# Logits in an array of their own, the overflow test of layer 2 moved into the gap between the layers, filler products 12/24 to 4/32, and a third of the one-hot table on ScalarE

## The diff under test

The logit columns move from `x_dram` into an array `l_dram` (2304 x 8), zeroed at the start. For each expert of layer 1 POOL issues two more scatters, of the logits, ahead of the result's; the last expert's logits are computed ahead of its result. Layer 2 reads `l_dram` by one transfer with 288 bytes in a run, where there were two with 32. The overflow of layer 2 is tested behind `place(L2)`, no longer behind the last store, and POOL alone waits for the last stores. The fillers ahead of `place(L2)` go from 24 to 32, those within it from 12 to 4. The last six of the 18 one-hot tiles come from ACT, as relu(1 - (lane - lo)^2), a Square and a Relu for each.

```diff
-    WCOL = D + E
-    XW = D + 2 * E
+    WCOL = D
+    XW = D + E
+    l_dram = nc.dram_tensor("l_dram", (N, E), F32).ap()
@@ sync
-                sp.wait_ge(y_out[w], 16 * (L2.results // 2))
+                sp.wait_ge(yl_out[w], 16 * (L2.results // 2))
             overflow.run(L1, overflow_weights)
-            for a in range(NT // J):
-                sp.dma_start(lgd[:, a * J:(a + 1) * J, :], token_rows(x_dram)[:, a, :, D:WCOL]).then_inc(lgd_in, 16)
+            sp.dma_start(lgd[:].rearrange("p (a j) e -> p a (j e)", j=J),
+                         l_dram.rearrange("(a p j) e -> p a (j e)", p=P, j=J)).then_inc(lgd_in, 16)
             store_weights(2)
+            overflow.run(L2, overflow_weights)
             second_weights(L2)
...
-            overflow.run(L2, overflow_weights)
@@ gpsimd
+            def scatter_logits(e):
+                pool.wait_ge(yl_sb, L1.nt * (e + 1))
+                for t, (s, n) in enumerate(L1.tiles[e]):
+                    r = e * L1.nt + t
+                    G.indirect_dma_start(
+                        out=l_dram, out_offset=bass.IndirectOffsetOnAxis(ap=L1.rows_of[0:n, r:r + 1], axis=0),
+                        in_=yl[r % 2][0:n, :], in_offset=None,
+                        bounds_check=N - 1, oob_is_err=False).then_inc(yl_out[r % 2], 16)
...
-                    pool.wait_ge(known, 2)
+                    overflow.run(L2, overflow_rows)
...
+                    if L is L1:
+                        scatter_logits(e)
                     scatter(L, e)
...
-                overflow.run(L, overflow_rows)
+                if L is L1:
+                    overflow.run(L1, overflow_rows)
+            for w in range(2):
+                pool.wait_ge(y_out[w], 16 * (LAST // 2))
@@ scalar
+            def hot_third(n):
+                first = 2 * NT // 3
+                act.wait_ge(lo_sb, n)
+                for t in range(first, NT):
+                    i = t - first
+                    before = (n - 1) * (NT - first) + i
+                    if before >= 2:
+                        act.wait_ge(hot_act, before - 1)
+                    A.activation(dist[i % 2][:], lane[:], ACT.Square, bias=nlo[:, i:i + 1]).then_inc(dist_sb, 1)
+                    if i >= 1:
+                        near(t - 1, before - 1, (i - 1) % 2)
+                near(NT - 1, before, i % 2)
+            def near(t, before, u):
+                act.wait_ge(dist_sb, before + 1)
+                A.activation(hot[:, t, :], dist[u][:], ACT.Relu, bias=ones[:, 0:1], scale=-1.0).then_inc(hot_act, 1)
...
+            hot_third(1)
...
+            hot_third(2)
@@ vector
+                V.tensor_scalar(nlo[:], lo[:, 2 * NT // 3:NT], -1.0, None, ALU.mult).then_inc(lo_sb, 1)
...
-                for c in range(3):
+                for c in range(2):
...
-            result(E - 1)
             result_logits(E - 1)
-            for w in range(2):
-                dve.wait_ge(y_out[w], 16 * (L2.results // 2))
+            result(E - 1)
             overflow.run(L1, overflow_math)
...
+            overflow.run(L2, overflow_math)
             for half in range(2):
                 features(L2, 0, half)
...
-            for w in range(2):
-                dve.wait_ge(y_out[w], 16 * (LAST // 2))
-            overflow.run(L2, overflow_math)
@@ tensor
-                keep_warm(Y[0], 12)
+                keep_warm(Y[0], 12 if L is L1 else 4)
...
+                    if t == 2 * NT // 3:
+                        pe.wait_ge(hot_act, n * NT // 3)
...
-            keep_warm(TR[0], 24)
+            keep_warm(TR[0], 32)
             place(L2)
+            overflow.run(L2, overflow_products)
...
-            overflow.run(L2, overflow_products)
```

More of the change, by code:

```diff
@@ L69, in build @@
     x_dram = nc.dram_tensor("x_dram", (N + 1, XW), F32).ap()
+    l_dram = nc.dram_tensor("l_dram", (N, E), F32).ap()
     L1.source, L2.source = x_dram, x_dram
     L1.target, L2.target = x_dram, out
-    L1.width, L2.width = D + E, D
     def up32(n):
@@ L109, in build @@
     assert 3 * L1.nt * XW * 4 <= 2 * ROWS
-    yrow = [at(f"yrow{u}", YROW + u * XW * 4, [P, XW]) for u in range(2)]
+    yrow = [at(f"yrow{u}", YROW + u * D * 4, [P, D]) for u in range(2)]
     hs = [at(f"hs{u}", HS + u * L1.n * 4, [P, L1.n]) for u in range(2)]
@@ L140, in build @@
     assert XA + NT * XW * 4 <= R0 and ATT + 2 * NT * NH * 4 <= PS and 4 * KV >= 2 * W and 4 * KV + NT * NH * GH * 4 <= 3 * W
[L143 to L146, removed]
+    ov_w1, ov_w2 = at("ov_w1", 6 * W, [P, KC, F]), at("ov_w2", 7 * W, [P, FC, D])
+    ov_xt = at("ov_xt", R0, [P, KC, BLOCK])
+    ov_ht = at("ov_ht", R0 + KC * BLOCK * 4, [P, FC, BLOCK])
+    ov_rows = at("ov_rows", R0 + (KC + FC) * BLOCK * 4, [OP, OT, XW])
+    ov_yt = at("ov_yt", R0 + (KC + FC) * BLOCK * 4 + OT * XW * 4, [P, KC, OP])
     ov_scaled = at("ov_scaled", HS, [OP, D])
-    ov_ht = at("ov_ht", R1 + ROWS, [P, FC, BLOCK])
     zero = at("zero", HS, [P, D])
-    assert 2 * W + KC * BLOCK * 4 <= R1 - R0 and FC * BLOCK * 4 <= ROWS and D * 4 <= SM - HS
-    assert OT * XW * 4 + KC * OP * 4 <= ROWS
+    assert (KC + FC) * BLOCK * 4 + OT * XW * 4 + KC * OP * 4 <= R1 - R0 and D * 4 <= SM - HS
     hot = at("hot", SM, [P, NT, P], F32R)
@@ L180, in build @@
     mx, mn = const("mx", [NT]), const("mn", [NT])
-    lgb, lgd = const("lgb", [NT, E]), lg[:, :, 0:E]
+    lgb, lgd = const("lgb", [NT, E]), const("lgd", [NT, E])
+    yl = [const(f"yl{u}", [E]) for u in range(2)]
     sh, ex = const("sh", [NT, E]), const("ex", [NT, E])
@@ L185, in build @@
     rs, high, lo, se = const("rs", [NT]), const("high", [NT]), const("lo", [NT]), const("se", [NT])
+    nlo, dist = const("nlo", [NT // 3]), [const(f"dist{u}", [P]) for u in range(2)]
     hk = const("hk", [L2.nt, NT])
@@ L237, in build @@
         cleared = sem("cleared")
+        lo_sb, dist_sb, hot_act = sem("lo_sb"), sem("dist_sb"), sem("hot_act")
         turn_sb, gslot_sb = sem("turn_sb"), sem("gslot_sb")
@@ L249, in build @@
         y_done, y_sb, y_out = sem("y_done"), sem("y_sb"), two("y_out")
+        yl_sb, yl_out, ov_lout = sem("yl_sb"), two("yl_out"), sem("ov_lout")
         lgb_sb, lgd_in = sem("lgb_sb"), sem("lgd_in")
@@ L406, in _ @@
             G.memset(xa[:, NT - 1, 0:D], 0.0)
+            G.memset(ex[:], 0.0)
             G.iota(lane[:], [[1, P]], base=0, channel_multiplier=0, allow_small_or_imprecise_dtypes=True)
@@ L425, in _ @@
             pool.dma_start(x_dram[N:N + 1, :], xa[0:1, NT - 1, :]).then_inc(spare_out, 16)
+            pool.dma_start(l_dram.rearrange("(a p j) e -> p a (j e)", p=P, j=J),
+                           ex[:].rearrange("p (a j) e -> p a (j e)", j=J)).then_inc(spare_out, 16)
             for _ in range(OT):
@@ L456, in overflow_rows @@
                 G.sem_inc(held, 1)
+                if L is L1:
+                    for t in range(OT):
+                        G.indirect_dma_start(
+                            out=l_dram, out_offset=bass.IndirectOffsetOnAxis(ap=ov_rows_of[:, t:t + 1], axis=0),
+                            in_=yl[t][0:OP, :], in_offset=None,
+                            bounds_check=N - 1, oob_is_err=False).then_inc(ov_lout, 16)
+                    pool.wait_ge(ov_lout, (n + 1) * (16 * OT))
+                    G.sem_inc(held, 1)
                 for t in range(OT):
@@ L459, in overflow_rows @@
                         out=L.target, out_offset=bass.IndirectOffsetOnAxis(ap=ov_rows_of[:, t:t + 1], axis=0),
-                        in_=yrow[t][0:OP, 0:L.width], in_offset=None,
+                        in_=yrow[t][0:OP, 0:D], in_offset=None,
                         bounds_check=N - 1, oob_is_err=False).then_inc(ov_out, 16)
@@ L474, in scatter @@
                     r = L.results + col
-                    pool.wait_ge(y_sb, r + 1)
+                    pool.wait_ge(y_sb, L1.nt * (e + 1) if L is L1 else r + 1)
                     G.indirect_dma_start(
                         out=L.target, out_offset=bass.IndirectOffsetOnAxis(ap=L.rows_of[0:n, col:col + 1], axis=0),
-                        in_=yrow[r % 2][0:n, 0:L.width], in_offset=None,
+                        in_=yrow[r % 2][0:n, 0:D], in_offset=None,
                         bounds_check=N - 1, oob_is_err=False).then_inc(y_out[r % 2], 16)
@@ L484, in _ @@
                     pool.wait_ge(x_out, 16 * NCH)
-                    pool.wait_ge(spare_out, 16)
+                    pool.wait_ge(spare_out, 32)
+                else:
+                    for w in range(2):
+                        pool.wait_ge(y_out[w], 16 * (L2.results // 2))
                 pool.wait_ge(w_out, 16 * (NT // J) * (1 if L is L1 else 2))
@@ L637, in features @@
                     A.copy(xth[:, i * k:(i + 1) * k, 0:L.sizes[e]], turned_ps(L, e, i)).then_inc(xt_hi, 1)
+            def hot_third(n):
[13 more added lines that the diff above has]
+                A.activation(hot[:, t, :], dist[u][:], ACT.Relu, bias=ones[:, 0:1], scale=-1.0).then_inc(hot_act, 1)
             def exps(n):
                 act.wait_ge(shifted, n)
```

(36 more changed lines are left out.)

## The program it belongs to

```python
kv = einsum('bhsd,bhse->bhde', k, v);  o = einsum('bhsd,bhde->bhse', q, kv)
x  = o / sqrt(mean(o*o) + 1e-6) * g_norm            # 2304 x 512
# layer 1, rows with x @ w_skip > 0
e  = argmax(x @ w_gate);  x = x + prob[e] * (relu(x @ w1[e]) @ w2[e])
# layer 2, the first 576 rows of each expert
e  = argmax(x @ w_gate2); out = prob[e] * (relu(x @ w1b[e]) @ w2b[e])
```

## The kernel as it stood

| | |
|---|---|
| device time, median of 3 (lowest, highest) | 579.34 us (576.54, 579.76) |
| profiled execution, its own time / its span | 579.63 us / 577.9 us |
| busy share PE, DVE, ACT, POOL | 94%, 55%, 48%, 28% |
| layer 1 experts, 106.2 to 270.0 us | PE busy 162.8 of 163.8, granted clock 1.00, POOL busy 68.8 |
| layer 2 experts, 308 to 540 us | PE busy 232.0 of 232.0, granted clock 1.00 |
| the gap, 274.0 to 284.0 / 284.0 to 296.5 / 296.5 to 308.0 us | granted clock 0.83 / 0.73 / 0.85 |
| in the gap, 277 to 279 / 281 to 282.6 / 288 to 292 / 294 to 300.7 us | granted clock 0.50 / 1.00 / 0.50 / 1.00 |
| layer 1: the three one-hot operations on DVE | 92.44 to 95.13 us |
| layer 1: products of the last third of the table | 95.18 to 96.13 us |
| one activation on ACT over 128 x 144 (`ex`) / 128 x 192 (`ht`) | 0.32 / 0.37 us |
| first gather of layer 2 issued / its first product | 297.30 / 303.42 us |

### Its profile

How to read it: one execution, slowest core, us unless ns; L and a number is a source line. 1 busy time by engine, 2 the same in 40 slices (tenths; PEclk the granted TensorE clock), 3 DMA queues, 4 the chain that set the end, 5 groups by cost and what they waited for, 6 DMA issues and landing times.

```text
span 577.9 us, 10238 instructions
## 1 busy us (share of the span) xinstructions
PE 544.4 (94%) x4000; PEld 486.4 (84%) x4001; DVE 320.3 (55%) x661; ACT 276.2 (48%) x597; POOL 163.9 (28%) x163
## 2 busy tenths in 40 slices
PE   7689999999999999997689999999999999999993
PEld 7678779899999999997679889898987979797881
DVE  0114999868868877886345635355353627355410
ACT  1018962667757766863004635255353536354420
POOL 6002662353363264324130020130402113130101
PEclk9798998999999999999888999999999999999998
DMA  8995332797567576720129752735645361420000
GB/s 278 396 410 198 154 130 77 241 398 283 209 231 252 201 277 218 252 81 21 25 59 338 293 201 64 251 121 167 221 146 186 121 251 50 168 55 19 14 19 13
DMA packets 46805, 102.43 MB, mean 177 GB/s; under 512 B 11531, under 2 KB 11531, under 8 KB 46752
## 3 DMA queue, kind: packets, MB, share of 16 engines
q1 hardware_dynamic: 39328, 86.23, 41.6%
q0 software_dynamic: 5536, 15.41, 8.3%
q10 hardware_dynamic: 1888, 0.07, 0.2%
HBM read 89.70 MB, written 13.51 MB: 179 GB/s over the span
## 4 chain that ended last, share of the span: by engine, by line
PE 82%; DVE 8%; DMA 4%; issue 2%; ACT 1%; SPq 1%; POOL 0%; POOLq 0%; DVEq 0%
PE bank L1189 8%; PE bank L1157 8%; PE bank L1191 8%; PE bank L1190 8%; PE bank L1139 8%; PE bank L1144 7%; PE bank L1143 7%; PE bank L1145 7%; PE bank L1120 4%; PE bank L1159 3%; PE bank L1141 3%; PE bank L1174 3%; PE bank L1024 3%; DMA vin<-in_v 3%; PE bank L1067 2%
## 5 line engine op out<-in xcount | busy, mean ns | idle before, releaser
L909 DVE TENSOR_TENSOR w2l<-w2raw,w2h 128x512 fp32r<-128x512 f32 x128 | 88.4, 690 | 64.4 <-ACT w2h L609 61.8
L476 POOL DMA_INDIRECT out_rows<-yrow,rows_of x24 | 25.5, 1063 | 212.5 <-ACT yrow L672 198.4
L1143 PE MATMUL bank<-xt,w1h 128*128 128x352 f32 (+6 forms) x256 | 79.5, 311 | 0.0
L1144 PE MATMUL bank<-xt,w1h 128*128 128x352 f32 (+6 forms) x256 | 79.5, 311 | 0.0
L1145 PE MATMUL bank<-xt,w1l 128*128 128x352 f32 (+6 forms) x256 | 79.3, 310 | 0.0
L609 ACT CAST w2h<-w2raw 128x512 fp32r<-128x512 f32 x128 | 78.4, 613 | 0.0
L1189 PE MATMUL bank<-w2h,ht 128*128 128x512 f32 (+6 forms) x192 | 77.1, 401 | 0.0
L1190 PE MATMUL bank<-w2l,ht 128*128 128x512 f32 (+6 forms) x192 | 75.7, 394 | 0.0
L1191 PE MATMUL bank<-w2h,ht 128*128 128x512 f32 (+6 forms) x192 | 75.6, 394 | 0.0
L1157 PE MATMUL bank<-ht,w2h 128*128 128x384 f32 (+5 forms) x256 | 69.3, 353 | 0.6 <-DVE yt L930 0.6
L1139 PE MATMUL bank<-xt,w1h 128*128 128x384 f32 (+5 forms) x256 | 68.6, 351 | 0.3 <-DVE xt L961 0.3
(11 more groups left out here) (140 smaller groups left out, 987.3 us busy)
## 6 DMA issues: line engine op xcount, KB each, us to landing
w1raw<-in_moe_w SPq DMA_DIRECT2D x16, 2048.0 KB, 9.4
w2raw<-in_moe_w SPq DMA_DIRECT2D x16, 2048.0 KB, 9.3
x_dram<-xa SPq DMA_DIRECT2D x6, 792.0 KB, 3.3
qin<-in_q SPq DMA_DIRECT2D x4, 1152.0 KB, 14.6
kin<-in_k SPq DMA_DIRECT2D x3, 1152.0 KB, 17.7
vin<-in_v SPq DMA_DIRECT2D x3, 1152.0 KB, 18.6
kin<-in_k SPq DMA_DIRECT2D x2, 576.0 KB, 5.6
vin<-in_v SPq DMA_DIRECT2D x2, 576.0 KB, 6.8
```

The source lines that it names most:

```text
L909: V.tensor_tensor(w2l[:, f, :], w2raw[g % 2][:, f, :], w2h[:, f, :].bitcast(F32), ALU.subtract)\
L1143: T.matmul(ps, w1h[:, c, cols], xth[:, c, 0:n], start=(c == 0), stop=False)
L1144: T.matmul(ps, w1h[:, c, cols], xtl[:, c, 0:n], start=False, stop=False)
```

## Expected

PE was taken to bound both layers' experts at full clock, so time moves only in the gap, layer 1's placing and the end: -2.5 - 2.3 + 0.4 - 1.2 = -5.6 us, so 573.7 us, range 570 to 577.5.

## Timing with the edit

Change in run time: +2.4%.

The changed kernel takes 592.71 us (median of 6, 587.71 to 594.35), the one before beside it 578.41 us (median of 6, 576.54 to 581.04): a ratio of 1.0236 with a 95% interval of 1.0188 to 1.0285; the profiled execution took 594.35 us, its span is 592.7 us. The profiled execution is the slowest of the six. The kernel is slower by about 14 us where 5.6 us less were forecast.

What follows compares the result with a forecast made beforehand.

Steps and rivals of the forecast that it cites:

- the scatters that POOL gains fall into idle time: Both layers' experts: PE is busy at full clock, POOL's added scatters use its idle time, so the change adds nothing there.
- Logits earlier: Gap between the layers: last logits 0.7 us earlier, one read-back transfer with longer runs saves about 1.8 us; together -2.5 us.
- Placing in the gap: Gap: with four fillers and ACT making 12 activations at 0.3 us each, the last six products end near 293.3 us; -2.3 us.
- With four fillers the table decides: Gap's placing: DVE's one-hot table, ready at 292.36 us, rather than the fillers, sets when PE's products start.
- The 32 fillers ahead of the gap's placing: Gap: they end near 284.4 us against counts near 283.9, cost about 0.5 us, and keeping PE's clock up returns about as much.
- ACT's third in layer 1: Layer 1's placing: fillers stay, and ACT's third of the one-hot table comes about 0.4 us later than DVE's; +0.4 us.
- The end: End of the kernel: dropping the overflow branches behind the last store's landing gives -1.2 us.
- Layer 2 unchanged: Layer 2's experts: PE is busy throughout at full clock and the change adds nothing to it there.
- strongest way to the other side: Activations of 0.75 us with waits: layer 1 loses 5.5 us, kernel about 582 us; no own chance, slower overall 0.05.

## Looking back

### Why the prediction was wrong

**The main cause: two small scatters ahead of the gather.** For each expert of layer 1 the change has POOL issue two scatters of logits ahead of the result's two, and the gather of the rows for a later expert stands behind them. The prediction said that "the scatters that POOL gains fall into idle time". POOL was idle for more than half of layer 1's experts (95 of 164 us), but not at that point: its work there hangs on the expert's result, and PE on the gather. It is a loop: a gather lands, PE transposes its rows and returns the result of the expert before, DVE finishes that result, POOL issues its scatters and then the next gather. Before, this took 19.55 us (13.35 us from the transposes at 157.46 to the last gather's issue at 170.81, and 6.20 to land), and PE's own work for an expert 19.8 to 21.7 us. In the five rounds that became longer, the rows had been there 1.4, 1.5, 0.8, 0.6 and 0.05 us ahead of their transposes before the change: that was all the reserve, and two scatters take 3.0 us (170.40 to 173.40). The loop grew to 22.2 us and became the pace. Layer 1's experts went from 164.4 to 175.7 us, with 6.0 us of PE idle in those five rounds and 5.6 us more busy time, nearly all of it in the last two, where the granted clock fell to 0.50 (1.2 GHz) after PE had waited. With the gather moved ahead of the logit scatters, and all else of the change kept, the experts took 164.7 us and the kernel 581.86 us; with the scatters alone added to the kernel before, 177.9 us and 593.90 us. The loss stands and falls with the order, whether or not the rest of the change is there.

The Trainium skill, "DMA: Bandwidth & Descriptors", section "Anatomy of one DMA — SWDGE (gpsimd) path", gives a DMA from GpSimd a fixed part of about 2.0 us and a part that grows with its bytes. The trace agrees in part: the 16 scatters of logits landed 2.4 us after their issue (median), but in the same kernel the result's scatters of the first five experts took 6.5 to 8.1 us. What held the gather back is another time, that of POOL's issue: 0.9 to 1.7 us for a scatter with rows of 32 bytes and 0.9 to 1.3 us for one with rows of 2 KB in the kernel after. In POOL's queue a scatter of logits is as dear as one of results.

**Logits earlier, by their place ahead of the result and by one transfer in place of two, -2.5 us: right.** From the last return to the logits on DVE it took 8.62 us in place of 10.90, -2.3 us: the last logits were ready 0.7 us earlier, and the read-back took 1.90 us in place of 3.83.

**Placing in the gap, with ACT's third and 4 fillers for 12, -2.3 us: a third of it.** From the logits to the first gather it took 12.72 us in place of 13.55, -0.8 us. "With four fillers the table decides" failed: PE was idle for 2.2 us ahead of the products, the granted clock in them was 0.50, and they took 3.99 us for 2.39. With the whole table on DVE they took 3.99 us as well, so ACT's third bought nothing here. That 12 fillers in place of 4 would keep the clock up was not tried.

**The 32 fillers ahead of the gap's placing, a cost of 0.5 us that the clock returns: did not occur.** They ended 1.66 us ahead of the counts that they were to delay.

**ACT's third in layer 1, +0.4 us: mis-sized.** The 12 activations took 4.2 us (93.71 to 97.90), about 0.70 for a dependent pair of Square and Relu, where 3.6 us were estimated, PE waited 1.05 us for the last of them, and its fillers, which follow the products, ended at 106.9 us as the last thing ahead of the transposes. From the first operation on layer 1's logits to its first product it took 20.6 to 21.5 us in three kernels with ACT's third and 19.5 to 19.7 in three with the table on DVE: +1.0 to +2.0 us. In the two with the larger loss the last six products took 1.45 us, in the third 0.83 us: there PE's clock adds to the wait.

**The end, -1.2 us: the sign was wrong.** It grew from 9.45 to 12.10 us. The branches that went lay beside POOL's closing drain, with which the span ends and which runs from 570.5 to 577.7 us before the change, so they cost nothing. The change made POOL wait for the last landing ahead of the drain, 1.3 us (without that wait the end took 10.84 us), and the 17 DMAs that POOL gained lengthen the drain from 6.86 to 8.24 us.

**Layer 2 unchanged: right**, 260.76 us in both. The start of the kernel, 86.62 and 88.31 us to the first routing operation, was not in the sum; in four kernels of the experiments with the same attention part it took 86.25, 86.97, 87.00 and 87.33, so no cause is claimed for it.

The strongest way to the other side that was named, activations of 0.75 us each with their waits, was put at about 582 us (its own terms, 5.5 less 2.5 less 1.2 us, give 581.1) and was not what happened: they took 0.35 us each. A queue that delays a gather was not among the ways weighed. Without that delay the forecast would have missed as well: with the gather moved ahead the kernel still took 3.4 us more than the one before. In its profile the gap had gained 3.0 us, layer 1's placing lost 1.0 and the end 2.7; for the rest of the 3.4 us no cause is shown.

### What to carry to other kernels

An engine that is idle for half a stage has no slack where its work hangs on a result and another engine waits for what it issues next: follow the loop from one landing to the next and compare its length with the busy engine's work for a round. In such a queue put new issues behind those that somebody waits for; here that order alone was worth 11 us. And a wait at the end, or a branch, is only worth what it adds to the engine that finishes last.

### What the hardware showed that was not expected

POOL's closing drain took 6.86, 8.01 and 8.24 us in kernels in which POOL had issued 83, 97 and 100 DMAs: about 0.083 us for each. That it is proportional rests on these three counts. Waits of 6.0 us in all on PE, in five experts of layer 1, went with 5.6 us more busy time, nearly all of it in the two experts in which the clock fell: after PE had been busy 0.56 of 2.00 us, the windows of the kernel after read (stretch, its length, busy us and instructions of PE, PEld, DVE, ACT, POOL, then the granted clock, the share of DMA, GB/s)

```profile
204.00:206.00 2.00, 0.56 (x4) 0.28 (x3) 1.83 (x7) 1.23 (x4) 0.00 (x0) 1.00 0.08 25
206.00:208.00 2.00, 2.00 (x10) 1.30 (x10) 0.67 (x2) 0.56 (x2) 0.00 (x0) 0.72 0.35 59
208.00:210.00 2.00, 2.00 (x9) 1.42 (x8) 0.65 (x2) 2.00 (x3) 0.70 (x1) 0.50 0.84 287
210.00:212.00 2.00, 2.00 (x10) 2.00 (x11) 0.63 (x2) 0.16 (x1) 2.00 (x2) 0.50 1.02 391
212.00:214.00 2.00, 2.00 (x11) 2.00 (x11) 0.69 (x1) 0.00 (x0) 1.97 (x1) 0.58 0.75 293
214.00:216.00 2.00, 2.00 (x18) 2.00 (x17) 0.79 (x5) 1.15 (x2) 0.00 (x0) 1.00 0.05 18
```

with 9 to 11 products in 2 us where the clock is 0.50 to 0.72 and 18 when it is back. In the rounds that end at 161.4 and 183.5 us, in which PE was idle 0.49 and 0.86 us in all, the clock stayed at 1.00.
